# Where the visits of the next batch stand in an MLP of 48 half steps, and where half of batch 0's x2 is loaded

### What is the reference?

```python
# decayed linear attention, 4 batches, 8 heads, 768 tokens, head size 48
state = alpha[:, :, t, :, None] * state + einsum('bhd,bhe->bhde', k[:, :, t], v[:, :, t])
y[:, :, t] = einsum('bhd,bhde->bhe', q[:, :, t], state)
...
# first block: x is [4, 768, 384]
u = x + real(fft(fft(x, axis=1), axis=2))
un = (u - mean(u)) / sqrt(var(u) + 1e-06)
x2 = u + relu(un @ w_ch1) @ w_ch2
# second block
h = relu(transpose(x2) @ w_tok1) @ w_tok2
u2 = x2 + transpose(h)
out = u2 + relu(u2 @ w2_ch1) @ w2_ch2
```

### What was edited?

The half steps without a visit were 3, 7, 14, 21 and 28, and become 0, 1, 7, 14 and 22. The first visit of the next batch (which only turns a tile) so stands in half step 2 and not in 0. The norm's `un` buffer, free after tile 5 of MLP 3, takes the first half of batch 0's x2; only the second half still waits for the end of the last `mlp_in`. The splits of `w_tok1` and of x2 for batch 0 alternate by halves.

```diff
-PAUSES = (3, 7, 14, 21, 28)
+PAUSES = (0, 1, 7, 14, 22)
...
+    def x2_loaded(b, half):
+
+        return un[:, :, :] if isinstance(b, int) and b + half == 0 else xr[:, 3 * half:3 * half + 3, :]
...
-            def load_x2(b):
+            def load_x2(b, half):
                 sp.wait_ge(s_mid, MID_PRIMED + 32 * (b + 1))
-                if b == 0:
+                if b:
+                    sp.wait_ge(s_u2, NC * b)
+                elif half:
                     sp.wait_ge(s_hp, MLP * B)
                 else:
-                    sp.wait_ge(s_u2, NC * b)
-                for half in range(2):
-                    sp.dma_start(xr[:, 3 * half:3 * half + 3, :], mid[b, :, half * 3 * DM:(half + 1) * 3 * DM]
-                                 ).then_inc(s_xr[half], 16)
+                    sp.wait_ge(s_unT, NC * B)
+                sp.dma_start(x2_loaded(b, half), mid[b, :, half * 3 * DM:(half + 1) * 3 * DM]).then_inc(s_xr[half], 16)
...
+            load_x2(0, 0)
             store_mid(B - 1, 0)
-            load_x2(0)
+            load_x2(0, 1)
             store_mid(B - 1, 1)
             for b in range(1, B):
-                load_x2(b)
+                for half in range(2):
+                    load_x2(b, half)
                 store_out(sp, b - 1)
...
# ACT
-                act.activation(x2h[:, cols, :], xr[:, cols, :], ACT.Copy).then_inc(s_x2hi, 1)
+                act.activation(x2h[:, cols, :], x2_loaded(b, half), ACT.Copy).then_inc(s_x2hi, 1)
...
             for half in range(2):
                 weight_hi(2 * (NA + NW4) + half)
-            for half in range(2):
                 split_x2(0, half)
...
# DVE
-            weight_lo(NA + NW4)
             for half in range(2):
+                weight_lo(NA + NW4, half)
                 split_x2(0, half)
             mlp_sum(B - 1, 1)
-            weight_lo(NA + NW4 + 1)
+            for half in range(2):
+                weight_lo(NA + NW4 + 1, half)
```

More of the change, by code:

```diff
@@ L1091, in split_x2, with weight_lo @@
                 dve.wait_ge(s_x2hi, b * 2 + half + 1)
-                dve.tensor_tensor(x2l[:, cols, :], xr[:, cols, :], x2h[:, cols, :].bitcast(F32), ALU.subtract
+                dve.tensor_tensor(x2l[:, cols, :], x2_loaded(b, half), x2h[:, cols, :].bitcast(F32), ALU.subtract
                                   ).then_inc(s_x2lo, 1)
[L1095 to L1100, removed]
-            weight_lo(NA + NW4)
+            def weight_lo(i, half):
+                dve.wait_ge(s_whi, 2 * i + half + 1)
+                dve.wait_ge(s_wlo, 2 * i + half)
+                src, hi, lo = halves(i, half)
+                dve.tensor_tensor(lo, src, hi.bitcast(F32), ALU.subtract).then_inc(s_wlo, 1)
             for half in range(2):
+                weight_lo(NA + NW4, half)
                 split_x2(0, half)
             mlp_sum(B - 1, 1)
-            weight_lo(NA + NW4 + 1)
+            for half in range(2):
+                weight_lo(NA + NW4 + 1, half)
             def split_u2(b, t):
```

### What did one profiled run look like?

The page is one execution under the profiler, slowest core; times in us unless marked ns, Lnnn a source line. Parts: engine busy times, 40 slices in busy tenths (PEclk is TensorE's granted clock), DMA queues, the critical chain, the costliest instruction groups (busy, mean ns, idle before and its releaser), DMA issues.

```text
span 924.7 us, 14642 instructions
## 1 busy us (share of the span) xinstructions
PE 894.2 (97%) x5376; PEld 861.7 (93%) x5376; DVE 464.4 (50%) x1127; ACT 311.6 (34%) x826; POOL 206.3 (22%) x360
## 2 busy tenths in 40 slices
PE   8888899998999998999999999999999999999998
PEld 5777799998999998999999998999999999999998
DVE  6876887647767558766472225321332142323121
ACT  4764444423544324544323322211121112112111
POOL 3763453202334012333013332000200020002000
PEclk9989899999999999999999999999999999999999
DMA  9904022022130040220017001100200020000000
GB/s 248 348 1 116 1 58 58 27 61 56 58 85 1 27 116 27 58 59 27 1 69 231 26 19 66 45 26 1 77 0 26 0 77 0 26 0 26 0 26 26
DMA packets 14360, 50.81 MB, mean 55 GB/s; under 512 B 1408, under 2 KB 5632, under 8 KB 12368
## 3 DMA queue, kind: packets, MB, share of 16 engines
q1 hardware_dynamic: 13728, 46.95, 16.4%
q0 software_dynamic: 576, 3.15, 0.9%
HBM read 40.66 MB, written 9.44 MB: 54 GB/s over the span
## 4 chain that ended last, share of the span: by engine, by line
PE 86%; DVE 9%; issue 2%; ACT 2%; POOL 1%; DMA 0%; DVEq 0%; ACTq 0%; SPq 0%
PE bank L1155 24%; PE bank L1157 24%; PE bank L1156 24%; PE bank L1169 4%; PE bank L1188 3%; PE bank L1193 2%; PE bank L1178 1%; DVE ext L735 1%; PE bank L1334 1%; PE bank L1287 1%; DVE suf L765 1%; PE bank L1399 1%; PE bank L1163 1%; PE bank L1340 1%; DVE at L840 1%
## 5 line engine op out<-in xcount | busy, mean ns | idle before, releaser
L1030 DVE SCALAR_TENSOR_TENSOR hl<-bank,hh 128x384 fp32r<-128x384 f32 x192 | 106.9, 557 | 335.1 <-ACT hh L649 335.0
L649 ACT ACTIVATE hh<-bank 128x384 fp32r<-128x384 f32 x192 | 94.4, 491 | 357.9 <-PE bank L1157 357.8
L1155 PE MATMUL bank<-nh,w1h 128*128 128x384 f32 x288 | 102.7, 356 | 0.4 <-DVE nl L986 0.4
L1155 PE MATMUL bank<-w2h,hh 128*128 128x384 f32 x288 | 101.4, 352 | 0.2 <-DVE u L1045 0.2
L1155 PE MATMUL bank<-u2h,w3h 128*128 128x384 f32 x288 | 97.0, 337 | 0.9 <-DVE u2l L1111 0.9
L1157 PE MATMUL bank<-nh,w1l 128*128 128x384 f32 x288 | 97.5, 339 | 0.0
L1156 PE MATMUL bank<-nl,w1h 128*128 128x384 f32 x288 | 97.2, 337 | 0.0
L1157 PE MATMUL bank<-w2h,hl 128*128 128x384 f32 x288 | 97.0, 337 | 0.0
L1155 PE MATMUL bank<-w4h,hh 128*128 128x384 f32 x288 | 96.9, 337 | 0.0
L1156 PE MATMUL bank<-w2l,hh 128*128 128x384 f32 x288 | 96.6, 335 | 0.0
L1157 PE MATMUL bank<-u2h,w3l 128*128 128x384 f32 x288 | 96.3, 334 | 0.0
(11 more groups left out here) (145 smaller groups left out, 1879.1 us busy)
## 6 DMA issues: line engine op xcount, KB each, us to landing
qkap<-qka SPq DMA_DIRECT2D x15, 1008.0 KB, 6.7
vt<-v SPq DMA_DIRECT2D x16, 288.0 KB, 7.9
raw_a<-w_ch SPq DMA_DIRECT2D x6, 768.0 KB, 9.9
mid<-u SPq DMA_DIRECT2D x8, 576.0 KB, 2.8
raw_b<-w_ch SPq DMA_DIRECT2D x6, 768.0 KB, 6.0
xr<-mid SPq DMA_DIRECT2D x8, 576.0 KB, 4.2
out<-u SPq DMA_DIRECT2D x8, 576.0 KB, 2.8
raw_t<-w_tok SPq DMA_DIRECT2D x2, 768.0 KB, 6.0
```

The lines of the kernel that those rows point to most:

```text
L649: act.activation(hh[:, s % 4, :], bank[s % 2][:, 0:HALF], ACT.Relu).then_inc(s_hhi, 1)
L1030: dve.scalar_tensor_tensor(out=hl[:, s % 4, :], in0=bank[s % 2][:, 0:HALF], scalar=0.0, in1=hh[:, s % 4, :].bitcast(F32), op0=ALU.max, op1 ...
L1155: pe.matmul(out_ap, wh, rh, start=first, stop=False)
```

### How fast was the old version?

| | |
|---|---|
| median of 3 runs | 926.37 us (921.09 to 926.94) |
| the profiled execution's own time | 926.46 us |
| its span | 924.7 us |
| PE (TensorE matmul) busy | 894.2 us, 97% |
| DVE (VectorE) busy | 464.4 us, 50% |
| ACT (ScalarE) busy | 311.6 us, 34% |
| POOL (GpSimd) busy | 206.3 us, 22% |
| MLPs 0, 1, 2, 3 begin at about | 92, 217, 345, 473 us |
| the second block begins at | 558.6 us |

### Faster or slower?

Change in run time: -0.83%.

| | median | runs | ratio |
|---|---|---|---|
| before | 923.72 us | 8 (921.09 to 926.94) | |
| changed | 916.16 us | 8 (915.56 to 919.15) | 0.9917 (0.9897 to 0.9938) |

The change takes 7.6 us off, 0.8%. The two profiled executions took 926.46 and 916.13 us, 10.3 us apart: more than the medians, so not all of that difference belongs to the change.

A forecast was written before the change was run, and what follows sets the result against it. TensorE was taken to bound the kernel, idle for only 30 of 924.7 us. The terms 4 + 3.2 - 0.3 gave 7 us less, so 919.2 us, range 914 to 924.

The forecast's parts named there:

- two idle places of TensorE: The start of MLPs 0, 1 and 2, expected to give 4 us, and the crossing to the second block, 3.2 us.
- Starts of MLPs 1 and 2: TensorE loses 3.3 us in each at the first visits' turn; 1.3 us of each was expected back.
- its backlog: DVE stays full at the MLP starts, with visits in half steps 2 to 6 without a pause; no separate size given.
- The row of norm tile 3: At the MLP starts, the norm's small operations were to come one preparation earlier on DVE; no separate size given.
- Start of MLP 0: TensorE loses 4.4 us there and its clock falls to 0.79; 1.5 us was expected back.
- TensorE has one more piece of the MLP to do before that turn: At the starts of MLPs 0 to 2, visits two half steps later give TensorE this work; 4 us together with earlier norm operations.
- The crossing: Into the second block, half of x2 already loaded removes nearly all the 1.9 us x2l wait and slow stretch: 3.2 us.
- the weight splits would still end near 556.8 us: At the crossing to the second block, the end of the weight splits was to stay at about that time.
- The visit beside the three sums: Half step 28's sums now share DVE with a visit, expected to cost about 0.3 us.
- The way to the other side: DVE's backlog moves to half steps 3 to 6 and 28 to 31; three MLPs lose 3 to 4 us more each: 932 us.

### Why was the prediction right, and where its terms were off?

The forecast was 7 us less, by two idle places of TensorE; measured are 7.6 us less (923.72 to 916.16 us, ratio 0.9917, 0.9897 to 0.9938). The cause is that TensorE's idle time at the starts of MLPs 1 and 2 and at the crossing to the second block fell by 5.7 us: 2.0, 2.0 and 1.7 us between the same events of the work in the two traces. With the visits' half steps alone the kernel took 919.23 us beside 923.3 before, with the early load alone 921.23 us. The rest, about 2 us, fits a low clock that comes less often, as told below; it is no more than the interval of the ratio leaves open (5.7 to 9.5 us).

That 7 came so near to 7.6 is luck in part. In MLPs 1 and 2 I was 1.4 us too low, in MLP 0 I counted 1.5 us that aren't there, at the crossing I was 0.7 to 1.5 us too high, and the clock of the rest of the kernel wasn't in the sum. The 919.2 us were also reckoned from 926.37 us, the median of three runs; eight runs have 923.72 us, and most of the 3.0 us between 919.2 and 916.16 is this.

**Starts of MLPs 1 and 2: right in mechanism, too small.** Of the 3.3 us that TensorE lost in each I expected 1.3 us back, and it is 2.0. TensorE had waited at the first visit's turn; each half step by which that turn moved back removed about 1 us of idle time (3.3, 2.4 and 1.3 us of 12 with none, one and two). I held back for DVE, which is full there (11.3 of 12 us, as before the change), and reckoned that its backlog would come out again in half steps 3 to 6. It didn't: in the 12 us behind these TensorE is busy for 11.99 us, and was for 12.00 before. The row of norm tile 3 came 1.4 us earlier relative to the start (229.61 us before, 225.32 us with the change, in an MLP that starts 2.9 us earlier), as I had expected, since one visit's preparation (L765, L771, L780, some 1.1 us) no longer stands ahead of it. That row alone isn't the gain: with the first visit one half step later and not two, the row was as early and 1 us was lost again.

**Start of MLP 0: wrong.** I gave 1.5 us, and no gain shows: TensorE is busy 7.62 of the first 12 us both before and after. The time from the split of norm tile 0 to the statistics in MLP 1 fell by 0.45 us (134.18 to 133.73), but it was 134.02 us when the changed kernel was run again and 133.29 us with the visits in their old half steps, so this is scatter. The step that failed is "TensorE has one more piece of the MLP to do before that turn" taken as a gain here as well. The sum had no term for what stands behind that piece. In MLP 0 there is no MLP before it to finish, so TensorE ran through its pieces by 94 us and stood 3.9 us at the turn of norm tile 3, whose row DVE began only at 97.56 us. Moving that turn two half steps back alone was no help: the time was 918.85 us, with a wait of 4.7 us for the visit's copy qz, which stood in ACT's queue behind the row of norm tile 4. Putting the copies ahead of the row as well gave 916.5 us and a wait of 3.0 us; doing only that gave 916.74 us, not told apart from the changed kernel's 916.16 and 917.05 us. Two queues in order each held the same place. The Trainium skill's page "PSUM — Partial Sum Buffer" says, under "Engine vs sequencer instructions", that the queues of ScalarE, VectorE and GpSimd are strictly first in, first out and that matmuls start in program order; the trace agrees, with ACT idle 0.95 us for the norm's scale while the copy that TensorE wanted was next.

**The crossing: its wait right, its clock overstated.** I gave 3.2 us: 1.9 us of wait for x2l, and some 1.3 us for a stretch in which the clock was 0.60 (16 instructions in 4 us; I wrote that 23 would fit, it is 25). In the two profiles 1.7 us of wait and 1.7 us behind it went. But with the old load in place and the visits moved, the same wait of 2.0 us was followed by 25 instructions in 4 us at full clock. So the slow stretch is not a fixed price of the wait, and the load alone took 2.1 us off by medians, 2.5 us by ratio. I wrote that the weight splits would still end near 556.8 us, 4.7 us after the start of the load. That fits: with the change the load of the second half starts at 545.2 us and the first product stands at 549.9 us, 4.7 us later, where before it stood 6.5 us later. Alternating the splits of `w_tok1` and x2 by halves had no part in it: in the old order the time was 915.73 us.

**The visit beside the three sums: 0.3 us expected, nothing found.** With half step 28 left out of the visits again MLPs 1 and 2 took 125.94 and 123.07 us instead of 125.92 and 123.06.

**The way to the other side,** a time of 932 us, needed DVE's backlog to cost 3 to 4 us more for each MLP. DVE was as full as it assumed, and TensorE still lost less, since the work in its own queue ahead of the wait grew.

**What made up the rest of the 7.6 us.** The average granted clock of a run goes with its time. Among 25 runs of the kernel before on one chip, ten at 0.994 had a mean span of 921.3 us and five at 0.998 one of 918.8 us. Three runs of the changed kernel at 0.998 spanned 913.9 us, 4.9 us less than before at the same clock. The means over all runs differ by more: the clock is 0.9939 for those 25 and 0.9958 for the changed kernel's first 8. The difference of these means, 0.0019 of some 920 us, is 1.7 us. So 5 to 6 us are idle time and about 2 us are low clock that came less often. The kernel before, too, must have run without some of its slow stretches: an estimate from the average clocks (twice the share that is missing to 1.00, times the span) gives about 17 us at half clock in its profiled run (0.991) and under 4 us in the whole of each run at 0.998, too little for both the stretch at the start of MLP 0 (nearly 7 us) and the one behind the crossing (3.4 us). That it came less often because of the shorter waits is likely, not shown: the number of stretches in a profile varies with nothing changed.

**What was left on the table.** With the norm of tiles 3 to 5 as a whole four half steps later, and the first hidden tile rounded before it, the kernel took 913.35 us, ratio 0.9892 (0.9868 to 0.9916) to the kernel before, and TensorE had no idle time in the first 12 us of MLP 1 and 0.6 us in the 12 us behind. Its start of MLP 0 still loses 2 us of four, later than before. Whether DVE's total work there or once more the order sets that wasn't settled: moving the norm's turns again gave 913.57 us.

### What carries over to other kernels?

When an engine that works in order stands at a wait, count the work of its own queue that could stand ahead of the wait: each piece (9 matmuls, 1.6 us) moved there removed about 1 us of idle time, though the engine it waited for stayed as busy as ever. Look also at the next wait in that queue: where it comes soon, as in MLP 0 here, the time is lost there. Before moving a waiting instruction back, look at what comes next in every queue that feeds it; where two queues stop for the same late producer, mending one of them may give nothing, as here, and the list of waits only changes its name. Don't compare two profiled executions end to end: take the time between the same events of the work, since 2.5 of the 10.4 us here lay in a part that the change didn't touch.

### What did the runs show of the hardware?

- Waits of about 2 us are sometimes followed by a stretch of low clock and sometimes not. Behind the same wait at the crossing (1.9 and 2.0 us) the clock was 0.60 over 4 us in one execution and 1.00 in another, of two kernels that do the same work there. With 3.3 us of idle time in 12 at the start of MLPs 1 and 2 (the kernel before) it stayed at 1.00, and with 2.4 us (one half step left out) it fell at the start of MLP 2 only. At the start of MLP 0, where the most idle time stands close together (4.4 of 12 us in the kernel before and in the changed one), it fell in all 14 profiles (in the two with the late norm moved back from 108 us on, behind 2.0 and 2.5 us of idle time in four).
- It falls to one level: the lowest windows of 3 us all read 0.50, which is 1.2 GHz. The Trainium skill's page "TensorE: Matmul & The Clock Gate", in its Part 1 on the clock gate, has these two levels, 1.2 and 2.4 GHz, and says that how busy TensorE was shortly before decides between them. That agrees with the windows, where every low stretch in the MLPs and at the crossing came behind idle time, as the one from 104 to 108 us (2.01 of 4 us busy) ahead of a window at 0.57.
- Such stretches are much of the scatter between runs of one kernel: its runs at an average clock of 0.994 were 2.5 us longer than those at 0.998, and among 17 runs on another chip the kernel before ranged from 918.5 us of span at an average clock of 0.998 to 925.2 us at 0.991.
